# Attention steps: both halves of a couple's value products in one run, and a score chunk moved to the step before

**Profiler page.** The page is one execution under the profiler, slowest core; times in us unless marked ns, Lnnn a source line. Parts: engine busy times, 40 slices in busy tenths (PEclk is TensorE's granted clock), DMA queues, the critical chain, the costliest instruction groups (busy, mean ns, idle before and its releaser), DMA issues.

```text
span 677.2 us, 14740 instructions
## 1 busy us (share of the span) xinstructions
PE 665.2 (98%) x5135; PEld 593.5 (88%) x5135; DVE 504.7 (75%) x1180; ACT 409.8 (61%) x839; POOL 92.1 (14%) x136
## 2 busy tenths in 40 slices
PE   8999999999999999999999999999999999999996
PEld 6889898989898999579999999999998988899995
DVE  4777777777777777676666676676999998887873
ACT  5767676666666666554656475666676655445542
POOL 6714050505041200220000000000000000101001
PEclk9999999999999999999999999999999999999999
DMA  7679969898989510469990752041200000001001
GB/s 178 158 218 260 250 147 240 193 244 199 244 192 248 118 29 6 176 230 386 400 384 22 278 199 84 15 156 57 83 0 1 1 0 1 32 16 47 1 0 47
DMA packets 95351, 93.83 MB, mean 139 GB/s; under 512 B 41920, under 2 KB 70976, under 8 KB 94784
## 3 DMA queue, kind: packets, MB, share of 16 engines
q1 hardware_dynamic: 91536, 84.39, 43.0%
q10 hardware_dynamic: 2320, 4.00, 2.0%
q0 software_dynamic: 1440, 4.72, 1.8%
HBM read 59.80 MB, written 16.78 MB: 113 GB/s over the span
## 4 chain that ended last, share of the span: by engine, by line
PE 89%; DVE 5%; ACT 2%; issue 1%; DMA 1%; POOL 0%; ACTq 0%; DVEq 0%
PE score_banks L1163 14%; PE pvT L904 12%; PE turn L924 12%; PE score_banks L1193 11%; PE score_banks L1178 10%; PE score_banks L875 5%; PE score_banks L876 5%; PE score_banks L1215 4%; PE pvT L1215 4%; PE turn L1215 4%; PE score_banks L881 2%; PE turn L825 2%; PE turn L1141 1%; PE turn L1150 1%; PE score_banks L1078 1%
## 5 line engine op out<-in xcount | busy, mean ns | idle before, releaser
L1263 ACT ACTIVATE prob<-score_banks,nmax 128x1152 f32<-128x1152 f32 x72 | 88.0, 1222 | 51.9 <-DVE nmax L1529 51.9
L924 PE MATMUL turn<-ident,prob 128*128 128x128 f32 x648 | 102.4, 279 | 0.6 <-DVE probT L1585 0.6
L1163 PEld LDWEIGHTS score_banks<-xsT,w_slot 128*128 128x128 f32 x832 | 94.7, 192 | 2.0 <-issue 1.0
L1163 PE MATMUL score_banks<-xsT,w_slot 128*128 x832 | 95.1, 275 | 0.7 <-ACT xsT L1397 0.7
L1268 ACT ACTIVATE probT<-turn 128x384 f32<-128x384 f32 x144 | 69.9, 487 | 35.4 <-PE turn L924 35.4
L924 PEld LDWEIGHTS turn<-ident,prob 128*128 128x128 f32 x648 | 75.1, 141 | 15.0 <-issue 11.0
L904 PE MATMUL pvT<-probT,v_sb 128*64 128x128 f32 (+1 forms) x1404 | 85.9, 269 | 0.0
L904 PEld LDWEIGHTS pvT<-probT,v_sb 128*64 128x64 f32 x1404 | 69.5, 137 | 11.8 <-issue 11.8
L1750 DVE TENSOR_TENSOR w_lo<-w_slot,w_hi 128x512 fp32r<-128x512 f32 x104 | 69.1, 688 | 3.3 <-ACT w_hi L1423 3.2
L875 PE MATMUL score_banks<-kT,qT 128*128 128x384 f32 x192 | 70.7, 368 | 0.2
L1519 DVE TENSOR_REDUCE nmax_part<-score_banks 128x1 f32<-128x768 f32 x72 | 68.3, 948 | 2.7 <-PE score_banks L876 2.5
(11 more groups left out here) (261 smaller groups left out, 1334.6 us busy)
## 6 DMA issues: line engine op xcount, KB each, us to landing
w_slot<-moe_w SPq DMA_DIRECT2D x16, 2048.0 KB, 17.1
slots_dram<-zeros SPq DMA_DIRECT2D x8, 1472.0 KB, 10.6
raw_k<-k SPq DMA_DIRECT2D x16, 288.0 KB, 6.7
v_sb<-v SPq DMA_DIRECT2D x16, 288.0 KB, 4.9
w_in_sb<-moe_w_in SPq DMA_DIRECT2D x2, 2048.0 KB, 7.7
w_out_sb<-moe_w_out SPq DMA_DIRECT2D x2, 2048.0 KB, 9.2
raw_q<-q SPq DMA_DIRECT2D x14, 256.0 KB, 3.6
qT<-q_hi SPq DMA_DIRECT2D x28, 128.0 KB, 2.3
```

The costliest lines, as they stand in the source:

```text
L924: last = pe.transpose(bank[:, j * P:(j + 1) * P], prob[:, s % 2, c * KC + j * P:c * KC + (j + 1) * P], ident[:, :])
L1163: last = pe.matmul(h1_bank[f % 4][:, 0:P], w1_e[:, d, f * P:(f + 1) * P], xsT[:, d, bass.ds((t % XS_RING) * P, P)], start=(d == 0), stop=( ...
L1263: act.activation(prob[:, s % 2, :].rearrange("p (c n) -> p c n", c=NC), scores[s % 2][:, :, 0:KC], ACT.Exp, bias=nmax[:, s:s + 1], accum_o ...
```

**Timings so far.**

| | before |
|---|---|
| median of 3 runs | 677.6 us (677.22 to 677.67) |
| span of the profiled execution | 677.2 us |
| PE busy | 665.2 us, 98% |
| PE weight loads busy | 593.5 us, 88% |
| DVE busy | 504.7 us, 75% |
| ACT busy | 409.8 us, 61% |
| value products (L904) | 1404, 85.9 us busy |
| transposes of probabilities (L924) | 648, 102.4 us busy |
| exponential (L1263) | 72, 1222 ns each, 51.9 us idle before them |
| chain that ended last | PE 89%, DVE 5%, ACT 2% |

**Task.**

```
# q, k, v: (2, 8, 1152, 64)
q_pool = q.reshape(B, H, S // 2, 2, D).mean(axis=3)      # 576 query rows for each batch and head
scores = scale * np.matmul(q_pool, k.transpose(0, 1, 3, 2))
scores = scores - np.max(scores, axis=-1, keepdims=True)
attn = np.exp(scores)
attn = attn / (np.sum(attn, axis=-1, keepdims=True) + 1e-09)
x = np.matmul(attn, v)                                   # then: gated experts, then an MLP
```

**Change tried.** All 36 value products of a couple now run in its first step of the two ("long"), the other ("short") has none. In the long step the third chunk of scores of tile s+2 is made at the end, behind a wait for the exponential of tile s+1; the short step then has no third chunk to make and puts its second chunk behind two batches of transposes. VectorE's wide maximum goes ahead of its scaling of outputs and its copy of the value products.

```diff
-                groups.append(((a, a + 1), step, step + 1, step + 2))
+                groups.append(((a, a + 1), step, step, step + 2))
...
+        def values_at(s, first):
+
+            found = at_step(s % SB, 1)
+            return None if first and found and found[1] else found
+
+        def third_chunk_early(s, first):
+
+            if values_at(s, first) or (first and s == 0):
+                return False
+            return s == 0 or values_at(s - 1, first) is not None
...
+                    values = values_at(s, first)
+                    early = third_chunk_early(s, first)
+                    ahead = not (final and s + 2 >= SB) and third_chunk_early((s + 1) % SB, first and s + 1 < SB)
...
                     pe.wait_ge(exp_done, g + 1)
-                    if not (final and s == SB - 1):
+                    if not early and not (final and s == SB - 1):
                         qk((s + 1) % SB, 2, first and s + 1 < TPH)
...
                             qk((s + 2) % SB, 0, first and s + 2 < TPH)
-                            qk((s + 2) % SB, 1, first and s + 2 < TPH)
+                            if not early:
+                                qk((s + 2) % SB, 1, first and s + 2 < TPH)
...
-                    if group is not None:
-                        if begins:
-                            pv_begin(group, it - ago)
-                        pv(group, n)
+                    if next_tile and early:
+                        qk((s + 2) % SB, 1, first and s + 2 < TPH)
+                    if values:
+                        pv_begin(values[0], it - values[1])
+                        pv(values[0])
 
                     pe.wait_ge(pt_copied_dve, g + 1)
...
                     turn_p(s, 2).then_inc(p_turned, 1)
+                    if ahead:
+                        pe.wait_ge(exp_done, g + 2)
+                        qk((s + 2) % SB, 2, first and s + 2 < TPH)
...
-                    pv(GB - 2, 1)
...
                     dve.tensor_copy(probT[:, pt_of[s], 0:KC], turn[0][:, 0:KC]).then_inc(pt_copied_dve, 1)
+                    if not (final and s + 2 >= SB):
+                        max_first((s + 2) % SB, g + 2)
                     if out_of and not (first and out_of[1]):
                         write_x(out_of[0], it - out_of[1], turn[0])
-                    if ends and not (first and ends[1]):
+                    if ends and not (first and ends[1]) and not (final and ends[0] == GB - 2):
                         end_group(ends[0], it - ends[1])
-                    if not (final and s + 2 >= SB):
-                        max_first((s + 2) % SB, g + 2)
```

More of the change, by code:

```diff
@@ L67, in build @@
     CHUNKS = N // CW
-    PV_SHARE = 8
     Q0 = FT + 1
@@ L891, in qk, with pv @@
                     last.then_inc(qk_done, 1)
-            def pv(k, n, bank=pvT):
+            def pv(k, bank=pvT):
                 tiles = groups[k][0]
@@ L897, in pv @@
                     todo = [(j, t, half, 0, P) for j in range(KT) for half, t in enumerate(tiles)]
-                    todo = (todo[:PV_SHARE], todo[PV_SHARE:])[n]
                 else:
@@ L906, in pv @@
                                      start=(j == 0), stop=(j == KT - 1))
-                if n == 1 or len(tiles) == 1:
-                    last.then_inc(pv_done, 1)
+                last.then_inc(pv_done, 1)
             def pv_begin(k, it):
@@ L1019, in pe_body @@
                 if final:
-                    pv(GB - 2, 1)
                     pe.wait_ge(pt_copied_act, 2 * NG)
-                    pv(GB - 1, 0, last_pv)
+                    pv(GB - 1, last_pv)
                     turn_o(GB - 2, it, turn[0]).then_inc(p_turned, 1)
```

**Outcome.** Slower: a run takes 3.2% more time than it did.

The changed kernel took 699.3 us (median of 4 runs, 699.0 to 699.4) against 677.6 us: a ratio of 1.0319 (95% interval 1.0307 to 1.0332), 21.7 us slower. Forecast were 693 us, in 683 to 702.

The account below looks back on a forecast made before the run. The prediction took TensorE to bound the kernel before and the exponential's wait to lengthen couples after: 8 x 0.36 + 4 x 0.55 - 4 x 0.36 = 3.6 us per iteration, 14.6 over four, perhaps 2 more; 693 us, range 683 to 702.

Parts of the forecast that it names:

- TensorE is the bound before: Attention steps of the kernel before: TensorE's weight loads follow one another without waits but 0.17 us gaps; 6.78 us a couple.
- merging removes two gaps of 0.17 us a couple: Changes between value products and transposes: two of four gaps go, 0.34 us from each of about 32 couples.
- The long step up to the chunk: TensorE's work in the long step before the moved third score chunk: 4.41 us, not overlapping the exponential's chain.
- the chain behind it: From the third chunk's first load through products, VectorE's narrow maximum and ScalarE's exponential: 2.73 us; couple's period about 7.14 us.
- the sign: Whole kernel: slower rather than faster, about 0.36 us a couple instead of 0.34 gained; chance of slower 0.87.
- ScalarE's copy and the transposes behind it: Short steps preparing the next head, 4 of 8 couples: some 0.9 us more, of which 0.33 to 0.36 was paid before.
- its transposes hide: Long steps preparing the next head, 4 couples an iteration: the 0.36 us of preparing transposes now hides in the wait.
- The semaphore's way to TensorE: Signal delay to TensorE: together with the last head's extra transposes, perhaps 2 us added to the whole time.
- the last head's extra transposes: Additional transposes at the last head: together with the semaphore's way to TensorE, perhaps 2 us added.

**Why the prediction was right, and where its sum was off.**

The main cause of the 21.7 us: with a couple's value products all in the long step, the short step has too little TensorE work to cover the chain from the third score chunk over VectorE's maximum to ScalarE's exponential, for which the next long step waits. Merging the products alone, with the chunk and VectorE's order as before, already took 703.6 us against 677.5. Four extra transposes in each short step cost 13.1 us in the kernel before and 0.9 us in the changed one: TensorE has idle time there now that it had not.

The steps of the prediction, one by one:

- *TensorE is the bound before, and merging removes two gaps of 0.17 us a couple.* Right. One more pair of gaps in each couple cost the kernel before 9.7 us, 0.30 us a pair, and the count of gaps ahead of value products fell from 71 to 39 in the changed kernel. The Trainium skill's page "TensorEngine Tiling (Array Packing)", under Key Properties, says that changing the tiling mode drains TensorE. The trace agrees for the couples, with 0.17 us at each change between value products, which use half the array's columns (128*64), and transposes (128*128). It does not for the ninth tile of a head (the one with the rows left over): behind its narrow products the transposes' weight loads start after 0.07 us (118.34 to 118.41 before).
- *The long step up to the chunk takes 4.41 us and the chain behind it 2.73; they cannot overlap.* Right in both parts: 4.41 us (113.18 to 117.59) and 2.73 us (117.59 to 120.32) in the trace after. So the sign was right: together they exceed the 6.78 us that a couple took before.
- *Where the short step prepares the next head, ScalarE's copy and the transposes behind it come into the cycle too, 0.9 us; where the long step does, its transposes hide.* Right. From the exponential's end to the next long step it is 0.88 us (120.32 to 121.20), and with the wide maximum first, putting the chunk back in front of the long steps' transposes cost 5.6 us, against 16 x 0.36 = 5.8.
- *The semaphore's way to TensorE, with the last head's extra transposes, adds perhaps 2 us.* Too small. Where the short step does not prepare, it is 0.15 us from the exponential's end to the next step's first load (113.03 to 113.18), which was hidden before. Where it does prepare, this time is already part of the 0.9.
- *VectorE's order was left out of the sum.* That was the missing term. In the ninth tile's step the value products are short, and the scaled outputs, now behind a 0.95 us maximum, hold up TensorE; putting the scaling back in front took 3.3 us off (699.3 to 696.0).

One head of nine steps shows where the forecast was off. The times run from the first weight load of one stretch to that of the next, in us (82.63 to 115.19 before, 85.87 to 121.20 after):

| stretch | before | after | more | forecast |
|---|---|---|---|---|
| ninth tile's step | 3.72 | 4.22 | 0.50 | 0 |
| couple, both steps prepare the next head | 7.41 | 7.96 | 0.55 | 0.55 |
| couple, long step prepares | 7.06 | 7.30 | 0.24 | 0 |
| couple, no step prepares | 7.28 | 7.83 | 0.55 | 0.36 |
| couple, short step prepares | 7.09 | 8.02 | 0.93 | 0.91 |
| head | 32.56 | 35.33 | 2.77 | 1.82 |

Eight such heads make 22.2 us, against 21.7 measured and 14.6 forecast. The couples whose short step prepares were forecast to within 0.02 us. The others lack 0.24 and 0.19, most of it the hand-over of 0.15: about 3.4 us in eight heads. The ninth tile's steps lack 8 x 0.50 = 4.0, of which the run with the scaling first took back 3.3. With the 2 us allowed for hand-over and last head the forecast's terms came to 16.6; it was given as 693, which is 15.4. The last head's extra transposes were not measured apart.

The danger of that order of VectorE was much larger than the 3 us show. In the kernel before, VectorE's new order alone took 703.0 us, because the 16 value products of a couple's first step cannot cover maximum and scaling. In the changed kernel the run of 36 covers them, except in the ninth tile's step. And going back to the old order there does not help but costs 2.7 us (701.9 in place of 699.3), since the wide maximum then waits for the copy of the value products and comes late for the exponential. So two of the three edits are neither good nor bad by themselves: the moved chunk costs 2.6 us with split products; with merged ones it gains 5.6 when the wide maximum goes first and 1.7 when it does not. Together the two reorderings repair 4.3 us of the merging's damage (703.6 to 699.3), and no more.

Why nothing better was found is in part argued: each couple has the exponential of the next tile between two blocks of TensorE work, and splitting the value products is what balances the blocks. Starting from the kernel with merged products and the scaling first, making the chunk ahead of the long step's last batch of transposes took 0.28 us out of the long block; it brought 2.4 us where 8.7 were expected. By the trace, the copies between the engines then became the limit of the short step; no run tested that.

**What to carry to other kernels.**

Joining split work saves its gaps only if the step it leaves still has more work than the longest chain of the other engines that ends there: add up that chain from one chunk's first load to the next step's first instruction, with the hand-over at its end, before moving work out of a step. When an instruction of VectorE is moved ahead of another, ask who waits for the one that comes later; here 0.95 us of maximum ahead of the scaled outputs cost 25 us in one kernel and about 3 in another. A cheap test for slack is a few dummy instructions on the engine in question: their price tells whether it is the bound there.

**What was not expected of the hardware.**

A profile can name a wait poorly: the 0.85 us hole ahead of the third batch of transposes stands as "issue" in the weight loads, while the same hole of the products' own row (PE) names the scaled outputs on VectorE. The two rows, from the kernel before with VectorE's new order alone:

```profile
110.83 0.31 PEld L924 LDWEIGHTS turn<-ident,prob 128*128 128x128 f32 x3 [0.85 <-issue]
110.86 0.52 PE L924 MATMUL turn<-ident,prob 128*128 128x128 f32 x3 [0.64 <-DVE x_tok L1574]
```

A transpose of 128 columns costs 0.12 us in a stream of six (0.75 us of weight loads) and, by the price of four extra ones in the kernel before, 0.106 us each (13.1 / 124).
